# The second query tile is loaded, turned and copied earlier inside the first attention tile

### What does this kernel compute?

```python
# q, k, v: (2, 8, 768, 64) float32
k_sum = k.reshape(B, H, nb, block, D).max(axis=3)       # block 32
v_sum = v.reshape(B, H, nb, block, D).mean(axis=3)
scores_l = scale * q @ k^T        # kept only where |i - j| < 16, else -1e9
scores_s = scale * q @ k_sum^T + log(32)
a = softmax(concat(scores_l, scores_s))                  # sum + 1e-9
x = a @ concat(v, v_sum)                                 # -> (1536, 512) tokens
# mixture of 8 experts, the best one of each token: relu(x @ w1[e]) @ w2[e], weighted
# gated MLP: (sigmoid(x @ w_gate) * (x @ w_val)) @ w_out, inner width 1536
```

### What does the change do?

The load of the second query tile moves ahead of the four loads of V's first rows. TensorE turns that tile ahead of the fourth group's scores instead of behind them, and ScalarE copies it ahead of the fourth group's exponentials instead of behind them. TensorE's wait for the gate weights moves from ahead of the second tile to the first product that reads them, in that tile's third step.

```diff
@@ SyncE @@
             sp.wait_ge(v_zeroed, 5)
+            load_q(1)
             load_v(0, range(4), v_first_loaded)
-            load_q(1)
             load_next_q(2)
@@ ScalarE @@
             vsum_copy(0)
+            qt_copy(1, 1)
             exps(3, 3, 0)
-            qt_copy(1, 1)
@@ TensorE @@
             sum_v(0, (2,))
+            turn_q(1, 1, 16)
             pe.wait_ge(kall_ready, 3 * HP)
             scores(0, 3, 0)
-            turn_q(1, 1, 16)
             pe.wait_ge(v_first_loaded, 64)
@@ TensorE, in tile() @@
                     if c == 3:
+                        if place == 1:
+                            pe.wait_ge(gates_loaded, 32)
                         if place != 0:
                             gate_logits(n - 1)
@@
             tile(0, 0, place=0)
-            pe.wait_ge(gates_loaded, 32)
             tile(1, 1, place=1)
```

### Where does the old version spend its time?

How to read it: one execution, slowest core, us unless ns; L and a number is a source line. 1 busy time by engine, 2 the same in 40 slices (tenths; PEclk the granted TensorE clock), 3 DMA queues, 4 the chain that set the end, 5 groups by cost and what they waited for, 6 DMA issues and landing times.

```text
span 604.4 us, 9680 instructions
## 1 busy us (share of the span) xinstructions
PE 579.2 (96%) x3060; PEld 493.0 (82%) x3061; DVE 304.5 (50%) x719; ACT 245.3 (41%) x546; POOL 95.6 (16%) x142
## 2 busy tenths in 40 slices
PE   5899999899799999999999999999999999999995
PEld 4699899798678888888888888888888888888883
DVE  7666568977656236422364433454333544333431
ACT  4666676432255235212333433343333434333331
POOL 5531500981111111111000000001000002000002
PEclk9999999799999999999999999999999999999998
DMA  9795347411645411261052333235333225333201
GB/s 251 170 263 147 91 121 254 163 58 8 230 155 192 172 53 35 104 208 43 28 161 86 102 105 104 73 93 166 105 105 102 86 74 173 106 104 101 73 1 70
DMA packets 100175, 71.54 MB, mean 118 GB/s; under 512 B 36144, under 2 KB 85296, under 8 KB 100144
## 3 DMA queue, kind: packets, MB, share of 16 engines
q1 hardware_dynamic: 96880, 60.59, 33.9%
q0 software_dynamic: 3264, 10.56, 4.9%
HBM read 61.31 MB, written 9.82 MB: 118 GB/s over the span
## 4 chain that ended last, share of the span: by engine, by line
PE 83%; DVE 7%; SPq 4%; issue 2%; ACT 2%; POOL 0%; DMA 0%; POOLq 0%; DVEq 0%; ACTq 0%
PE bank L1294 11%; PE bank L1296 11%; PE bank L1295 11%; PE bank L1307 5%; PE bank L1305 5%; PE bank L1306 5%; PE bank L1189 4%; PE bank L1210 4%; PE bank L1212 3%; PE bank L1191 3%; PE bank L1211 3%; PE bank L1190 3%; PE bank L1001 3%; PE bank L1009 2%; SPq L417 1%
## 5 line engine op out<-in xcount | busy, mean ns | idle before, releaser
L1742 DVE TENSOR_TENSOR hid<-bank,sig 128x512 f32<-128x512 f32 x36 | 24.9, 691 | 138.0 <-PE bank L1296 138.0
L762 ACT ACTIVATE probs<-probs,neg_max 128x184 f32<-128x184 f32 x96 | 42.2, 440 | 38.8 <-DVE neg_max L1417 38.5
L723 POOL DMA_INDIRECT out_dram<-o_sb,out_idx x12 | 11.7, 977 | 286.9 <-ACT o_sb L729 284.2
L1294 PE MATMUL bank<-x_hi,w_hi_g 128*128 128x512 f32 x144 | 56.5, 392 | 0.0
L1296 PE MATMUL bank<-x_hi,w_lo_g 128*128 128x512 f32 x144 | 56.1, 389 | 0.0
L1307 PE MATMUL bank<-w_hi_o,hid_lo 128*128 128x512 f32 x144 | 56.0, 389 | 0.0
L1295 PE MATMUL bank<-x_lo,w_hi_g 128*128 128x512 f32 x144 | 56.0, 389 | 0.0
L1294 PE MATMUL bank<-x_hi,w_hi_v 128*128 128x512 f32 x144 | 56.0, 389 | 0.0
L1295 PE MATMUL bank<-x_lo,w_hi_v 128*128 128x512 f32 x144 | 56.0, 389 | 0.0
L1296 PE MATMUL bank<-x_hi,w_lo_v 128*128 128x512 f32 x144 | 56.0, 389 | 0.0
L1305 PE MATMUL bank<-w_hi_o,hid_hi 128*128 128x512 f32 x144 | 56.0, 389 | 0.0
(11 more groups left out here) (259 smaller groups left out, 1223.3 us busy)
## 6 DMA issues: line engine op xcount, KB each, us to landing
stage_g<-in_moe_w_gate_dram SPq DMA_DIRECT2D x36, 256.0 KB, 3.1
stage_v<-in_moe_w_val_dram SPq DMA_DIRECT2D x36, 256.0 KB, 3.6
stage_o<-in_moe_w_out_dram SPq DMA_DIRECT2D x36, 256.0 KB, 2.6
w_raw<-in_moe_w_dram SPq DMA_DIRECT2D x4, 1024.0 KB, 6.3
w_raw<-in_moe_w_dram SPq DMA_DIRECT2D x2, 2048.0 KB, 11.4
y_tokens<-y_cur POOLq DMA_DIRECT2D x13, 256.0 KB, 2.3
q_in<-in_q_dram SPq DMA_DIRECT2D x12, 256.0 KB, 2.9
k_raw<-in_k_dram SPq DMA_DIRECT2D x16, 192.0 KB, 3.7
```

Of the source, the lines that this page charges most:

```text
L1294: pe.matmul(bank[w][:, :], w_hi[u][w][:, cols], x2_hi[:, tg, kk, :], start=(kk == 0), stop=False)
```

### How long did it take before?

| | |
|---|---|
| median of 3 runs | 606.6 us (606.46 to 607.37) |
| the profiled execution, its own time | 606.03 us |
| its span in the profile | 604.4 us |
| PE (TensorE matmul) busy | 579.2 us, 96% |
| PEld (weight load) busy | 493.0 us, 82% |
| DVE (VectorE) busy | 304.5 us, 50% |
| ACT (ScalarE) busy | 245.3 us, 41% |
| POOL (GpSimd) busy | 95.6 us, 16% |
| mean granted TensorE clock | 0.99 |

### What happened to the run time?

Change in run time: -0.2%.

| | before | after |
|---|---|---|
| median of 20 runs each | 606.61 us (605.73 to 608.61) | 605.66 us (604.34 to 606.59) |
| ratio of the times | | 0.998, 95% interval 0.9973 to 0.9987 |
| the profiled execution, span | 604.4 us | 605.0 us |
| PE busy | 579.2 us | 579.9 us |
| DVE, ACT, POOL busy | 304.5, 245.3, 95.6 us | 305.1, 245.4, 97.6 us |

The change gains 0.95 us by the medians, 1.2 by the ratio, where 1.6 was forecast. The profiled execution after has a span 0.6 us longer than the one before; at 606.59 us it is the slowest of its kernel's 20 runs. So the two traces have to be compared stretch by stretch.

A forecast was written before the change was run, and what follows sets the result against it. The prediction took TensorE to bound the kernel between the first exponentials and the steady tiles. Its terms, 1.4 + 0.15 = 1.55 us, took 606.6 to 605.0 us, range 604.2 to 606.2.

The forecast's parts named there:

- The q_t copy ahead of the fourth exponentials saves 1.4 us: Second query tile's copy on ScalarE ends near 21.9 us, so TensorE's fifth scores start near 22.05 instead of 23.46: 1.4 us.
- The gate wait is worth 0.15 us: TensorE's wait of about 0.2 us ahead of the turn at 30.24 goes; about 0.15 us of that gain is left.
- A late V row may keep some of it: Last V row lands at 27.8 us, outputs need it at 27.9; a landing 0.5 us later would cost that much.
- The sum: Gains of 1.4 and 0.15 us add to 1.55 us, taking the kernel from 606.6 to 605.0 us.
- The earlier query load costs one issue of 0.48 us and hurts nobody: Second query load ahead of V's rows delays these by 0.48 us; the first outputs need them only at 20.8 us.
- Later work carries the gain to the end: The 1.55 us gained early in the kernel reaches its end, since later work hangs on TensorE's progress.

### Why the forecast held in its total and not in its parts

The time, 605.66 us, lies in the forecast range of 604.2 to 606.2; the gain was 0.95 us by the medians against 1.6 forecast.

**The main cause.** The change took away TensorE's 1.48 us wait for q_t, but the time fell by 0.95 us only, as TensorE then stood 1.65 us for V's rows, 6 us after the fifth scores. What the change gains is set by SyncE's list of loads, which ends in V's last row, a query tile, and two loads of gate weights. Before, TensorE had to have the gate weights ahead of the second tile; in the changed kernel it first needs them 5 us later, and the last V row, with 0.7 us of work behind it, sets its place instead. Moving the gate wait alone took the kernel from 606.73 to 606.07 us, 0.66 of the 0.95. With the gate wait put back in the changed kernel no gain was shown (607.41 us, ratio 1.0009, 0.9993 to 1.0025), though half of its runs took under 606.6 us and half over 608.2, and in the profiled one, of 608.50 us, a lower clock of TensorE had some 1.1 us. With the wait for V's rows taken away, by loading and awaiting them pair of heads by pair, the change gained 2.24 us (604.46).

**The q_t copy ahead of the fourth exponentials saves 1.4 us.** Right as a step: the 1.48 us wait of TensorE vanished, and the fourth exponentials, moved behind, made nobody wait. Wrong as a term of the sum. With the gate wait moved and V's rows loaded as they are, the query tile's moves took the time from 606.07 to 605.66 us, 0.4; with V's rows loaded and waited for by pair of heads, from 605.93 to 604.46, 1.47. So the term was sized rightly for a TensorE that runs free, and about 1.1 us of it went into the wait for V's rows.

**The gate wait is worth 0.15 us.** This term was too small by some 0.5 us: the wait moved alone is worth 0.66 us (interval 0.1 to 1.4 by its ratio, so this run alone does not exclude 0.15), and with V's rows by pair of heads the same move took 606.74 to 605.93 us, 0.81. The 0.2 us was read from one trace, in which the weights landed at 30.20 and TensorE arrived at 30.0. In another trace of a kernel with the same waits it stood there 1.30 us. And a wait that is short because another one stands ahead of it grows when that one is removed: with the gate wait put back in the changed kernel TensorE stood 1.15 us for V's rows and then 0.82 us for the gate weights, more than the 1.48 us that it no longer stood for q_t.

**A late V row may keep some of it.** This was named as a risk, at 0.5 us, with the landing at 27.8 and the need at 27.9. It came in every trace that had the query tile's moves and V's rows loaded as they are: in the changed kernel the last V load was issued at 26.98 instead of 24.81 and landed at 29.2, and TensorE waited 1.65 us; with the query load put back it waited 1.59, with the gate wait put back 1.15. Loading and waiting by pair of heads took the changed kernel to 604.46 us. A margin of 0.1 us on one trace is no margin. Nor did these outputs need the row: it belongs to the sixth tile, and only the one semaphore for all 18 loads made them wait for it.

**The sum.** The two misses have opposite signs. By the moved gate wait alone (0.66 us) and what the query tile's moves added to it (0.4), the sum had 0.5 us too little for the one and 1.0 too much for the other. That the time still fell in the range is in part luck.

**The earlier query load costs one issue of 0.48 us and hurts nobody.** Right as far as the runs show: with the load put back the kernel took 605.61 us against 605.66.

**Later work carries the gain to the end.** Right on the whole: a TensorE 1.7 us earlier at 28 us made the kernel 1.47 us faster. A single trace doesn't show it. In the changed kernel's trace TensorE leads by 0.35 us at 104 us and is 0.55 behind at 131, as GpSimd's splitting of expert weights began 0.84 us after its ninth turn of an attended tile, against 0.06 us ahead of it in the kernel before. In the trace of the changed kernel with the query load put back it began 1.16 us ahead (102.75 against 103.91) and the stretch took 26.5 us, where the other two took 27.0 and 27.9. The way from TensorE to the end leads through the load of these weights. In all eight traces SyncE issued the expert's weights 6.81 or 6.82 us ahead of TensorE's ninth turn, so that a gain of TensorE carries over; but GpSimd could begin 5.65 to 7.66 us after the issue, and in the five traces in which it began latest TensorE's last turn came 27.05 to 27.07 us after GpSimd's start. The 2.0 us between the shortest and the longest of these times from issue to start is about the distance between the fastest and the slowest of the changed kernel's 20 runs (2.25 us), and the profiled execution of the change, with the longest, is its slowest run. That the lengths follow GpSimd's start is read from traces and was not tested by a run of its own.

**What stays open** is why V's loads are issued late. Every one of the eight traces has one or two long issues on SyncE between 23.5 and 26.8 us, of 0.9 to 2.3 us where the usual one takes 0.4 to 0.6, and they coincide with a packet of the instruction queue (below). In the kernels with the query tile moved they come at 23.6 to 24.6, some loads ahead of the end of V's list; otherwise at 24.5 to 25.6, on one of its last two loads. Whether the packet causes the long issue, and whether an earlier TensorE brings it forward, is open: no run took the packet away.

### What carries over to other kernels?

Before pricing a wait that is removed, list every wait within the next few microseconds of the same engine, with the moment at which each would have been satisfied, and take the latest as the new bound; a row of 0.2 us can hide a bound that is nearly level with the one removed. When the margin is under a microsecond and rests on a DMA, price both outcomes. Where loads are awaited all together, ordering and awaiting them in the order of use can be worth more than the reordering of compute that exposed them: here 1.2 us on top of 0.95, while on the kernel before, where other waits hid V's rows, it gave nothing (606.74 against 606.70 us).

### What did the runs show of the hardware?

**A long DMA issue beside a packet of the instruction queue.** DMA of the kernel after from 23 to 24 us and of the kernel before from 24 to 25 us (queue: packets, MB, share):
```profile
q1 hardware_dynamic: 554, 0.14, 59.7%
q8 instruction: 1, 0.02, 10.9%
q14 instruction: 1, 0.01, 4.0%
```
```profile
q1 hardware_dynamic: 693, 0.17, 74.8%
q8 instruction: 1, 0.02, 7.0%
```
In the kernel after SyncE's issue that began at 23.56 took 2.34 us, in the kernel before the one at 24.81 took 1.41. In all eight traces the packet of q8 stands in the microsecond in which the long issue begins or in the one beside it.

**The clock after waits.** The traces show TensorE's granted clock at 0.5 for a while behind some stretches with long waits: from 31 us in the changed kernel with the gate wait put back (busy 1.18 of 2 us from 29 to 31), and in the kernel after from 109 to 118 us. Its busy time by stretch (length; PE, PEld, DVE, ACT, POOL busy; granted clock, DMA share, GB/s) is
```profile
109.00:113.00 4.00, 1.99 (x15) 1.88 (x16) 3.97 (x13) 1.24 (x5) 3.84 (x4) 0.68 0.47 179
113.00:118.00 5.00, 5.00 (x24) 5.00 (x25) 4.96 (x9) 2.23 (x8) 4.92 (x3) 0.57 0.00 0
```
In the kernel before it is much the same:
```profile
109.00:113.00 4.00, 2.39 (x17) 2.29 (x18) 3.97 (x14) 1.79 (x8) 3.92 (x3) 0.78 0.58 215
113.00:118.00 5.00, 5.00 (x23) 5.00 (x22) 4.96 (x10) 2.24 (x9) 4.87 (x3) 0.50 0.11 42
```
With the query load put back it stayed at 1.00 through the same work, with less waiting:
```profile
109.00:113.00 4.00, 2.83 (x25) 2.74 (x24) 3.96 (x11) 2.62 (x11) 3.92 (x3) 1.00 0.40 152
113.00:118.00 5.00, 3.65 (x29) 3.13 (x28) 4.93 (x12) 1.44 (x5) 4.74 (x4) 1.00 0.14 52
```
Not every long wait is followed by it: in the kernel before with V's rows by pair TensorE was busy 0.86 of 2 us from 29 to 31, and the clock stayed at 1.00 from 31 to 34. The fall at 110 us stands in the kernel before too, and the changed kernel took the same time with the query load put back (605.61 against 605.66 us), so nothing here makes it an effect of the change.
